# A recurrent attention, a token mixer and a Fourier mixer: the first element's decays spread on chip by TensorE, gate rows in three parts, the output divided in PSUM

### Which function is being tuned?

```python
# q, k, v, o_gate: (2, 8, 768, 40); i_gate, f_gate: (2, 8, 768)
for t in range(S):                       # attention with gates, one state C per head
    m_new = np.maximum(f_gate[:, :, t] + m, i_gate[:, :, t])
    f_stab = np.exp(f_gate[:, :, t] + m - m_new)
    i_stab = np.exp(i_gate[:, :, t] - m_new)
    C = f_stab * C + i_stab * outer(v[t], k[t]);  n = f_stab * n + i_stab * k[t]
    y[t] = sigmoid(o_gate[t]) * (C @ q[t]) / np.maximum(np.abs(n . q[t]), 1.0)
x = y as (2, 768, 320)
u = x + (relu(x.T @ w_tok1) @ w_tok2).T                # mixing of tokens
x = u + relu(u @ w_ch1) @ w_ch2                        # 320 -> 1536 -> 320
u = x + real(fft(fft(x, axis=1), axis=2))
out = u + relu(layernorm(u) @ m_w_ch1) @ m_w_ch2       # 320 -> 1280 -> 320
```

### What was edited?

The decays of the first element no longer go through DRAM. TensorE spreads them: `decays(cc)` multiplies a selection matrix `sel` with R of chunk cc into the bank `EA_BANK`, and ScalarE's `decay(cc)` takes exp of that into eAb. The second element's decays are stored and loaded as before, with one store in place of six. R of chunks 1 to 5 is written by one VectorE instruction each (`spread_rows`) in place of four ScalarE activations. The gate rows come in three parts of 256 columns, and their steps are dealt out one or two at a time between the half-chunks. `finish` takes the denominator first, divides the output inside PSUM and multiplies with the gate last. There are two kw buffers, and the waits for y_read become waits for x_done. `result_hi` and `result_lo` of the first chunks come half a chunk later, at even n. The second tile of the mixing (tc = 1, whose bank is also EA_BANK) is computed after half-chunks 12 and 13. Loads, splits of weights and their order change: the first four pieces of weights are split in halves, the last ch1 pieces at n = 13 and 14, and the transform's constants from f = 9 of block 2 on. `rest(14)` comes before `mixed_lo(0)`.

```diff
-GATE_PARTS = [(0, CH), (CH, 2 * CH), (2 * CH, 4 * CH), (4 * CH, S)]
-PART_OF = [0, 1, 2, 2, 3, 3]
-
-SPLIT_AT = {1: (0,), 2: (1,), 5: (2,), 7: (3,), 9: (4,), 11: (5,), 13: (6,), 14: (7,), 15: (8,),
-            16: (9,), 17: (10, 11), 18: (12, 13), 19: (14,)}
-SPLIT_L1 = {1: 9, 3: 10, 4: 11, 6: 12, 7: 13, 9: 14}
+GATE_PARTS = [(0, 2 * CH), (2 * CH, 4 * CH), (4 * CH, S)]
+PART_OF = [0, 0, 1, 1, 2, 2]
+
+SP_PIECES = {2: (2,), 3: (3,), 4: (4, 5), 5: (6, 7, 8), 6: (9, 10), 7: (11, 12), 8: (13, 14)}
+GATE_AT = {1: (0,), 2: (1, 2), 3: (3, 4), 4: (5, 6), 5: (7, 8)}
+SPLIT_AT = {2: (0,), 3: (1,), 4: (2,), 5: (3,), 6: (4,), 7: (5,), 8: (6,), 9: (7,), 10: (8,), 11: (9,), 13: (10,),
+            14: (11, 12, 13), 15: (14,), 16: (15,), 17: (16, 17), 18: (18,)}
+SPLIT_L1 = {1: 14, 2: 15, 4: 16, 6: 17, 7: 18}
...
+PIECES = [(name, first + half, 384, n) for n, (name, first, _) in enumerate(LOADS[:4]) for half in (0, 384)]
...
-                sp.wait_ge(st_ea, 32 * (PART_OF[c] if b == 0 else 3))
+                if b == 1:
+                    sp.wait_ge(st_ea, 16)
...
+                    if b == 0:
+                        continue
...
             load_qk(0)
+            load_kv(0)
             load_o(0)
-            load_kv(0)
             load_qk(1)
             load_kv(1)
-            load_o(1)
+            load_scaled(1)
             load_piece(sp, 0)
             load_piece(sp, 1)
-            store_decays(1)
-            load_scaled(1)
-            load_piece(sp, 2)
-            load_piece(sp, 3)
+            load_o(1)
             for cc in range(2, NCC):
                 load_qk(cc)
-                if cc == 2:
-                    store_decays(2)
-                if cc == 4:
-                    store_decays(3)
+                if cc == NC:
+                    store_decays()
                 load_scaled(cc)
                 load_kv(cc)
                 load_o(cc)
-                for n in range(2 * cc, min(2 * cc + 2, N_ATT)):
+                for n in SP_PIECES.get(cc, ()):
                     load_piece(sp, n)
...
-                        pe.wait_ge(y_read, cc if cc > NC else NC - 1)
+                        pe.wait_ge(x_done, cc if cc > NC else NC - 1)
                     elif cc >= 2:
-                        pe.wait_ge(y_read, cc - 1)
+                        pe.wait_ge(x_done, cc - 1)
...
+            def decays(cc):
+
+                t = cc % 2
+                if cc == 1:
+                    pe.wait_ge(sel_ready, 1)
+                pe.wait_ge(spread_r, r_count(cc))
+                if cc >= 2:
+                    pe.wait_ge(ea_done, cc - 1)
+                for g in range(2):
+                    for r in range(2):
+                        mm = pe.matmul(EA_BANK[:, 2 * g * CH:2 * (g + 1) * CH], sel[:, g], R[:, t, r:4:2],
+                                       start=(r == 0), stop=(r == 1))
+                mm.then_inc(decay_done, 1)
...
+                if g == 0 and c < NC - 1:
+                    decays(c + 1)
                 if g == 1 and c < NC - 1:
                     to_state(c)
-                if g == 0 and c >= 2:
-                    mix_tokens(0, c - 2)
+                if g == 1 and c >= 2:
+                    mix_tokens(0, c - 2, (0,))
             step(12)
-            mix_tokens(0, NC - 2)
+            mix_tokens(0, NC - 2, (0,))
+            for c in range(2):
+                mix_tokens(0, c, (1,))
             step(13)
+            for c in range(2, NC - 1):
+                mix_tokens(0, c, (1,))
             mix_tokens(0, NC - 1)
             step(14)
...
-                act.activation(g_ah[:, cols], g_A[:, cols], ACT.Copy).then_inc(ah_done, 1)
-                act.activation(AB[0][0:H, cols], g_A[0:H, cols], ACT.Copy).then_inc(ab_hi, 1)
-                if part > 0:
-                    act.activation(g_ea[:, cols], g_A[:, cols], ACT.Exp).then_inc(ea_ready, 1)
+                act.activation(AB[0][0:H, cols], g_A[0:H, cols], ACT.Copy).then_inc(ah_done, 1)
...
-                for j in range(4 if cc > 0 else 0):
+                                   scale=roles[64:104, 4 + g:5 + g]).then_inc(spread_l, 1)
+                for j in range(4 if b == 1 else 0):
                     act.activation(R[0:GR, t, j], f32(AB[b][0:GR, cols]), ACT.Copy,
-                                   scale=roles[0:GR, j:j + 1]).then_inc(spread_done, 1)
+                                   scale=roles[0:GR, j:j + 1]).then_inc(spread_r, 1)
...
+            def decay(cc):
+                t = cc % 2
+                act.wait_ge(decay_done, cc)
+                if cc >= 3:
+                    act.wait_ge(qs_done, cc - 2)
+                    act.wait_ge(c_scaled, cc - 2)
+                act.activation(eAb[0:PR, t].rearrange("p a t -> p (a t)"), EA_BANK[0:PR, :],
+                               ACT.Exp).then_inc(ea_done, 1)
...
+                if g == 0 and 1 <= cc < NC:
+                    decay(cc)
+                if n == 0:
+                    select()
+                if n == 0:
+                    gate(0)
                 if n == 1:
-                    spread(1)
-                    gate(0)
+                    gates_hi(1)
+                if n == 2:
+                    sources_hi(1)
+                if n == 5:
                     gates_hi(2)
-                if n == 2:
+                if n == 6:
                     sources_hi(2)
-                if n == 5:
-                    gates_hi(3)
-                if n == 6:
-                    sources_hi(3)
                 if n == 7:
+                    act.activation(g_ah[32:32 + H, :], g_A[32:32 + H, :], ACT.Copy).then_inc(ah_done, 1)
                     act.activation(AB[1][0:H, :], g_A[32:32 + H, :], ACT.Copy).then_inc(ab_hi, 1)
                     act.activation(AB[1][64:64 + H, :], f32(g_bh[32:32 + H, :]), ACT.Copy).then_inc(ab_hi, 1)
+                if n == 9:
+                    act.activation(g_ea[32:32 + H, :], g_A[32:32 + H, :], ACT.Exp).then_inc(ea_ready, 1)
                 if g == 0 and cc >= 1:
                     gate(cc)
                     if cc + 1 < NCC:
                         spread(cc + 1)
-                if g == 1 and cc >= 1:
+                if g == 0 and 2 <= cc <= NC:
+                    result_hi(cc - 2)
+                if g == 1 and cc >= NC:
                     result_hi(cc - 1)
                 for m in SPLIT_AT.get(n, ()):
-                    if m < 9:
+                    if m < N_CH2:
...
+            pattern(0)
             gates_hi(0)
+            act.activation(identr[:, :], ident[:, :], ACT.Copy).then_inc(const_ready, 1)
+            act.activation(mask[:, :], mask_raw[:, :], ACT.Copy).then_inc(const_ready, 1)
             sources_hi(0)
             spread(0)
-            gates_hi(1)
-            sources_hi(1)
+            pattern(1)
+            spread(1)
...
-                    if k == 2 and f % 2 == 1:
-                        split_hi(N_ATT + f // 2)
+                    if k == 2 and f >= 9:
+                        split_hi(N_ATT + f - 9)
...
+                    for n in range(N_ATT + 3, N_DFT):
+                        split_hi(n)
...
+            def spread_rows(cc):
+                t = cc % 2
+                dve.wait_ge(gate_step, gates_at(PART_OF[cc], 9))
+                dve.wait_ge(ah_done, PART_OF[cc] + 1)
+                if cc < 2:
+                    dve.wait_ge(rl_ready, 2 * cc + 1)
+                else:
+                    dve.wait_ge(logw_done, 2 * (cc - 1))
+                    if cc >= 3:
+                        dve.wait_ge(decay_done, cc - 2)
+                dve.tensor_tensor(R[0:GR, t], f32(AB[0][0:GR, chunk_cols(cc)]).unsqueeze(1).to_broadcast([GR, 4, CH]),
+                                  roles[0:GR, 0:4].unsqueeze(2).to_broadcast([GR, 4, CH]),
+                                  ALU.mult).then_inc(spread_r, 1)
...
+                dve.wait_ge(fin_step, 4 * cc + 1)
+                dve.scalar_tensor_tensor(out=den[:, :], in0=Y[:, :, D], scalar=2.0, in1=den[:, :],
+                                         op0=ALU.mult, op1=ALU.max).then_inc(fin_step, 1)
+                dve.wait_ge(fin_step, 4 * cc + 2)
+                dve.reciprocal(rden[:, :], den[:, :]).then_inc(fin_step, 1)
+                dve.wait_ge(fin_step, 4 * cc + 3)
+                dve.tensor_tensor(Y[:, :, 0:D], Y[:, :, 0:D], rden[:, :].unsqueeze(2).to_broadcast([P, H, D]),
+                                  ALU.mult).then_inc(fin_step, 1)
                 dve.wait_ge(eo_done, cc + 1)
-                dve.scalar_tensor_tensor(out=xc, in0=xc, scalar=1.0, in1=Y[:, :, 0:D],
-                                         op0=ALU.add, op1=ALU.mult).then_inc(fin_step, 1)
-                dve.wait_ge(fin_step, 3 * cc + 2)
-                dve.scalar_tensor_tensor(out=den[:, :], in0=Y[:, :, D], scalar=2.0, in1=den[:, :],
-                                         op0=ALU.mult, op1=ALU.max).then_inc(y_read, 1)
-                dve.wait_ge(y_read, cc + 1)
```

(72 more changed lines are left out.)

193 lines of the change are left out of this document (100 added, 93 removed).

### What does the profiler show before the change?

How to read it: one execution, slowest core, us unless ns; L and a number is a source line. 1 busy time by engine, 2 the same in 40 slices (tenths; PEclk the granted TensorE clock), 3 DMA queues, 4 the chain that set the end, 5 groups by cost and what they waited for, 6 DMA issues and landing times.

```text
span 418.9 us, 6332 instructions
## 1 busy us (share of the span) xinstructions
PE 393.4 (94%) x2474; PEld 372.0 (89%) x2474; DVE 201.5 (48%) x400; ACT 146.9 (35%) x317; POOL 111.1 (27%) x102
## 2 busy tenths in 40 slices
PE   8767889699998999999989999999999999999997
PEld 4556778599997999999979989999999989999997
DVE  7684555445464244214892255544953454341330
ACT  5936454535733213101552104442722300240210
POOL 5261667606644300000445000090650000000000
PEclk9995989989999999999999999999999999999999
DMA  6666475612313000005002000144040000000001
GB/s 171 206 201 207 152 219 187 198 33 90 102 34 95 17 17 0 0 17 174 31 7 104 33 1 2 55 167 167 6 127 16 2 0 18 32 2 31 17 0 49
DMA packets 18707, 31.25 MB, mean 75 GB/s; under 512 B 2629, under 2 KB 10853, under 8 KB 18677
## 3 DMA queue, kind: packets, MB, share of 16 engines
q1 hardware_dynamic: 18244, 30.71, 22.9%
q10 hardware_dynamic: 432, 0.13, 0.1%
HBM read 26.86 MB, written 3.97 MB: 74 GB/s over the span
## 4 chain that ended last, share of the span: by engine, by line
PE 72%; DVE 7%; issue 7%; POOL 5%; DMA 4%; ACT 2%; SPq 2%; POOLq 0%; DVEq 0%; ACTq 0%
PE ps L589 26%; PE ps L568 17%; PE ps L689 5%; PE ps L669 3%; PE ps L443 3%; PE ps L571 3%; PE ps L570 3%; PE ps L526 3%; POOL ch_lo L1317 2%; PE ps L467 2%; PE ps L504 2%; DMA ea_scratch<-g_ea 2%; PE ps L544 2%; DMA qz<-in_qT 2%; PE ps L452 1%
## 5 line engine op out<-in xcount | busy, mean ns | idle before, releaser
L844 ACT ACTIVATE h_hi<-ps 128x384 fp32r<-128x384 f32 x88 | 43.4, 493 | 120.1 <-PE ps L571 120.1
L1077 DVE SCALAR_TENSOR_TENSOR h_lo<-ps,h_hi 128x384 fp32r<-128x384 f32 x88 | 48.5, 554 | 56.7 <-ACT h_hi L844 56.5
L589 PE MATMUL ps<-ch_hi,h_hi 128*128 128x320 f32 x144 | 45.6, 316 | 1.7 <-POOL ch_lo L1317 1.7
L1083 DVE TENSOR_TENSOR xt<-ps,xt 128x320 f32<-128x320 f32 x24 | 11.8, 492 | 72.9 <-PE ps L589 72.9
L589 PE MATMUL ps<-ch_hi,h_lo 128*128 128x320 f32 x144 | 44.5, 309 | 0.0
L589 PE MATMUL ps<-ch_lo,h_hi 128*128 128x320 f32 x144 | 44.5, 309 | 0.0
L589 PE MATMUL ps<-m_hi,h_hi 128*128 128x320 f32 x120 | 37.5, 313 | 0.6 <-POOL m_lo L1317 0.6
L589 PE MATMUL ps<-m_hi,h_lo 128*128 128x320 f32 x120 | 37.1, 309 | 0.0
L589 PE MATMUL ps<-m_lo,h_hi 128*128 128x320 f32 x120 | 37.1, 309 | 0.0
L568 PE MATMUL ps<-uT_hi,ch_hi 128*128 128x384 f32 x96 | 33.5, 349 | 1.7 <-DVE h_lo L1077 1.7
L1317 POOL TENSOR_TENSOR m_lo<-m_raw,m_hi 128x640 fp32r<-128x640 f32 x11 | 18.1, 1668 | 60.4 <-ACT m_hi L733 60.4
(11 more groups left out here) (153 smaller groups left out, 937.8 us busy)
## 6 DMA issues: line engine op xcount, KB each, us to landing
ch_raw<-in_ch SPq DMA_DIRECT2D x11, 384.0 KB, 5.6
m_raw<-in_m SPq DMA_DIRECT2D x11, 320.0 KB, 4.7
vs<-in_vs SPq DMA_DIRECT2D x12, 168.0 KB, 2.9
kT<-in_kT SPq DMA_DIRECT2D x24, 80.0 KB
qz<-in_qT SPq DMA_DIRECT2D x24, 80.0 KB
og<-in_o SPq DMA_DIRECT2D x12, 160.0 KB, 3.7
ks<-in_ks SPq DMA_DIRECT2D x12, 160.0 KB, 3.9
x_scratch<-xt SPq DMA_DIRECT2D x12, 160.0 KB, 1.8
```

Of the source, the lines that this page charges most:

```text
L589: mm = pe.matmul(bank, h[hx][:, f, i * P:(i + 1) * P], w[wx][:, f], start=(f == 0 and hx == 0 and wx == 0), stop=(f == FCH[k] - 1 and hx = ...
L844: act.activation(h[0][:, f], h_bank(k, f), ACT.Relu).then_inc(hhi_done, 1)
L1077: dve.scalar_tensor_tensor(out=h[1][:, f], in0=h_bank(k, f), scalar=0.0, in1=f32(h[0][:, f]), op0=ALU.max, op1=ALU.subtract).then_inc(hlo_ ...
```

### How long did it take before?

| | us |
|---|---|
| median of 3 runs | 420.7 |
| lowest, highest | 418.67, 421.16 |
| the profiled execution | 420.75 |
| its span, first to last instruction | 418.9 |
| TensorE matmul busy in it | 393.4 (94%) |
| VectorE, ScalarE, POOL busy in it | 201.5, 146.9, 111.1 |

### What was predicted before the run?

TensorE, busy 94% of the span, was taken as the bound: its work, holes and half-clock work. Gains of 2.3 + 9.9 + 1.1 + 2.1 + 2.5 = 17.9 us from 420.75 gave 403 us, range 396 to 413.

### Did it help?

Change in run time: -5.1%.

| | before | after |
|---|---|---|
| median, us | 419.69 (4 runs, 417.99 to 421.16) | 399.12 (4 runs, 396.33 to 404.07) |
| ratio | | 0.949, 95% interval 0.938 to 0.960 |
| profiled execution, us | 420.75 | 396.44 |
| its span | 418.9 | 394.6 |

The forecast was 403 us, its range 396 to 413. The change is worth some 5%. The four executions of the changed kernel fall into two pairs, 396.33 and 396.44 us at a mean granted clock of 1.0, and 401.79 and 404.07 us at 0.987 and 0.983; the profile is one of the first pair.

A forecast was written before the change was run, and what follows sets the result against it.

The forecast's parts named there:

- rival (a): First element's stretch: the waits go altogether, 47.6 us for it, 397 us in all; chance 0.15.
- part 2: TensorE's half-chunk 4 to the mixing back, 63.22 us: 45.6 of work plus 7.7 of waits, 53.3 us, gain 9.9.
- part 4: First hidden block: POOL's late ch piece no longer holds TensorE, in_chunk(16) freed earlier; gain 2.1 us, bounds 0 and 2.2.
- parts 4 and 5: First hidden block, gain 2.1 us; fold stage, splits moved off the folds, gain 2.5 us (1.5 to 2.8).
- n = 10: First element's stretch: the second element's R and a full split make W(11) late, 1.6 us.
- n = 14: First element's stretch: ScalarE's L, R and three splits, 2.5 us, stand before mixed_hi; 0.6 us lost.
- the xt wait goes: First element's stretch: ScalarE's wait for xt, 21.4 us there, ends because result_hi asks for a finish a chunk old.
- the finish: VectorE's finish with PSUM inputs: same length without POOL, its gain within holes already counted, so nothing added.
- (b): Loads bind: about 1.4 MB a chunk, the stretch at 60 us, 410 us in all; chance 0.22 together with (c).
- (c): VectorE and POOL collide in new places, such as R by VectorE; 409.5 us; chance 0.22 together with (b).
- (d): Another chain holds each chunk at 9 to 10 us, only parts 3 to 5 come; 415 us; chance 0.09.
- (e): Slower: decay waits put holes into every chunk, clock stays at 1.2 GHz in part 2; 443 us; chance 0.04.

The follow-up runs named there:

- two waits less: Changed kernel with a gate step moved from half-chunk 4 to 5, sources copy at n = 6 behind the gate, split of n = 10 at n = 11; 403.43 us.
- four parts undone: Changed kernel with xt waits at odd n, old finish, mixed_lo(0) before rest(14) and early splits of the transform's constants; decays stay on chip; 412.06 us.
- five undone: Changed kernel with xt waits, old finish, rest(14) order and early transform splits undone, and decays through DRAM again; 416.22 us.
- rest(14) behind: Changed kernel with mixed_lo(0) in front of rest(14) on VectorE again; 403.49 us.

### Why was the prediction right, and where it was not?

**The total** is 4 us below the forecast, at the time of rival (a) in the two executions at full clock. In the profiled pair the gain is 24.3 us and not 17.9; the median is nearer the forecast only because two of four executions lost clock. The stages outside part 2 came as worked out, within 0.1 us for the start and the mixing back, 0.7 and 0.3 for the others; part 4, 2.8 us, lies over its bound of 2.2. TensorE sat idle for none of the first hidden block and the fold stage, which is what parts 4 and 5 asked for; a pair of folds takes 0.88 us throughout.

**Part 2, the sum of holes,** is the term that was mis-sized: 7.7 us forecast, 47.90 - 44.33 = 3.6 measured. Of its items, n = 10 (1.6) and n = 14 (0.6) are there to a tenth, but in part by luck. The 1.6 holds an og wait of 1.05 us that had been priced apart. The 0.6 was put down to ScalarE's row of L, R and splits; measured, it is in_chunk(14) waiting for the end of finish(6), and with y_read in place of x_done it is gone. The other og and qz waits (2.5 together) and the copies at n = 7 (1.0) don't reach TensorE. The fall of the clock (2.0) is absent from the profiled execution and 5.2 and 6.8 us in the two slower ones. Not forecast: 1.38 us behind VectorE. The work was 1.3 us less than forecast, 44.3 for 45.6. The decays are not what was off: four products take some 0.72 us from the first start to the last modelled end and 0.55 from the first start to the next product's, as taken. So the 43.4 us worked out from the old profile must have been too much by some 1.3, and no run here shows where.

**Part 2, the step that named the cause,** fell: "the xt wait goes" was to be the gain. It is worth nothing in the kernel before and 1.4 us in the profiled span of the changed one (2.2 in the rest). I read it from the total of ScalarE's waits, 21.4 us. Such a total says who was late for ScalarE, not whether TensorE was late by it; the 2.04 us hole stood behind one instance, and when that was removed the loads, which I had called early holes only, took its place.

**Part 2, the finish,** priced at nothing since "the gain lies within the holes already counted", fell too. Finish stands in front of scores on VectorE; undone alone it brings a new hole of 2.09 us and costs 4.8 us in the profiled span, 6.2 by the medians, most of it clock. The prediction had the row that said so, 491 to 3449 ns, and priced only the xt that comes out of it, not who is queued behind. The Trainium skill (GPSIMD Engine Reference, Specifications) has VectorE instructions with two SBUF inputs contend with POOL; the new form with a PSUM operand at 486 to 500 ns and the old one at 491 to 4192 agree with it. The Trainium skill (Perfetto Trace Analysis, Optimizing Scalar/DVE Operations) gives VectorE an overhead of about 60 ns on SBUF and 125 ns on PSUM, an estimated 65 ns more for the PSUM form. That doesn't show: 488 and 499 ns against 491.

**The rivals.** (a), no waits, is nearest, through the time and not through its reason: three holes stay. (b), loads bind, is absent from the profiled execution, though its 1.4 MB a chunk was low: 237 GB/s over 47.90 us are 11.4 MB, 1.9 a chunk. Its place is right once: the queue behind chunk 5's three pieces is where the kernel with two waits less lost 7 us in its profiled execution. Without the three pieces three of four executions ran at full clock, against two of four, which tells nothing by itself. What the changed kernel's two slower executions did is open, for there is no trace of one. (c), VectorE and POOL in new places: R by VectorE took 0.68 us and once 1.16, as little as hoped for, and moving it back costs 1.9 us in the rest and more through the clock. The collision did come in a place that I hadn't named, the rounding copy at 0.97 us. (d) and (e) didn't happen.

**The account of the 21.8 us** between the medians of 420.9 and 399.1: four parts undone give 12.9, the decays' way 4.2 more, and 4.7 are left. Of these, 2.6 us are the first hidden block, by the traces of the kernel before and of the one with five undone. Some 2 us stay open, no more than a session's difference. They hold the gate rows' order and parts, R by VectorE, the halved splits and the two kw buffers. R has been measured (1.9 to 4.5 us against the changed kernel, not against this one); that kw was worth nothing was argued and not tried. By the other cut, the gain is about 409 - 396.5 = 12.5 us of work and holes and 11.8 - 2.6 = 9.2 us of clock.

### What carries over to other kernels?

A wait that an engine spends most time at is a suspect, not the bound: move it alone in the old kernel and look what is late next, and expect a gain only when what is late next goes with it. Price an instruction that grows beside POOL by everything that is queued behind it on VectorE; giving it one PSUM operand kept it at its shortest time. Report the clock's loss beside the time of each execution: with R by ScalarE the rest was steady within 0.1 us where the times scattered by 10, and most variants of the changed kernel stayed within 2. Time the kernel that the edits start from in the same session as the edits, or differences of 2 us can't be read.

### What did the runs show of the hardware?

- What a hole on TensorE costs in clock doesn't go by its length. In the traces, holes of 1.60 (changed kernel) and 1.70 us (R by ScalarE) cost nothing, 2.09 us (old finish) came with 3.4 us lost, 2.48 us (two waits less) with 6.8, and 4.07 us (rest(14) behind) with 1.7. Nor is it the same in each execution: with two waits less, one and the same kernel took 395.79 us at clock 1.0 and 404.56 at 0.983.
- After the hole of 2.48 us TensorE was busy without a gap from 53 to 67 us and its clock still had a mean of 0.52.
- A VectorE product of 128x320 with one input in PSUM took 486 to 500 ns in all of 24 cases with POOL as busy as before, one of two SBUF inputs 491 to 4192 ns. A copy with rounding took 0.97 us beside POOL and 0.28 the two other times.
- A store of a few KB took 4.7 and 6.75 us from issue to landing when other loads were in flight, 4.21 in the kernel before. What it holds up in the queue can be less: with the decays by DRAM, SyncE's waits put down to three stores were 7.9 us, of which 0.2 at the one of 6.75.
